# Attention and two MLP layers on one core: the second head's q and k operands of the first pair written in place by GpSimd, and the v load put behind the hot parts

### What is the reference?

```python
# attention: B, H, S, D = 2, 8, 768, 64; proj is 64 x 6
q_bits = (einsum('bhsd,dk->bhsk', q, proj) > 0)      # the same for k
mask = q_bucket[:, :, :, None] == k_bucket[:, :, None, :]
scores = where(mask, (1 / sqrt(D)) * q @ k.T, -1e9)
attn = softmax(scores)
x = (attn @ v).transpose(0, 2, 1, 3).reshape(B * S, H * D)      # 1536 x 512
# two MLP layers, d_ff = 2048
h = x @ w_in;  x = (P(h) / (Q(h) + 1e-6)) @ w_out      # P, Q: polynomials in h
h = x @ w_in2; out = (h - tanh(h)) @ w_out2
```

### What was edited?

For pair 0, GpSimd no longer splits q and k of both heads into the staging tiles. It writes the high parts of the second head's q and k into `opA[1]` and `opB[1]` and the low parts into `opB[1]`, on the partitions where the transfers put them, and counts them on a new semaphore `t_op1`. The sync engine's `copy_split(0, 1)` is left out, and `ops1` starts at 128, as `ops0` does. TensorE waits for `t_op1` before the first scores of the second head, and ScalarE before it overwrites the transposed q and k of pair 0. In `sync_att`, `load_v` of the next pair is issued behind the first head's `copy_hot` instead of ahead of it, for all pairs that have a next one.

```diff
-                "t_hi_q", "t_hi_k", "t_hi_kb", "t_lo"]
+                "t_hi_q", "t_hi_k", "t_hi_kb", "t_lo", "t_op1"]
...
-        FIRST_PAIR = {"aux": AUX_USES, "aux_act": AUX_ACT, "aux_dve": AUX_DVE}
+        FIRST_PAIR = {"aux": AUX_USES, "aux_act": AUX_ACT, "aux_dve": AUX_DVE, "hi": 2, "lo": 2}
... pe_att
+                if first and n + AHEAD == T:
+                    eng.wait_ge(loads["t_op1"], 6)
                 if n + AHEAD < TILES or not last:
                     pe_scores(eng, p, n + AHEAD)
... act_att
                 if first and n < 2:
+                    eng.wait_ge(loads["t_op1"], 3 * n + 3)
                     act_turned(eng, 1, n, 0)
... pool_first
+            mine = slice(D, 2 * D)
             for x in range(2):
+                hi_at = mine if x == 0 else slice(0, D)
+                lo_at = slice(0, D) if x == 0 else mine
                 eng.wait_ge(loads[("t_q", "t_k")[x]], 2)
-                pool_split_qk(eng, 0, x)
+                eng.tensor_copy(opA[1][x][mine, :], turned[x][mine, :]).then_inc(loads["t_op1"], 1)
+                eng.wait_ge(loads["t_op1"], 3 * x + 1)
+                eng.tensor_copy(opB[1][x][hi_at, :], turned[x][mine, :]).then_inc(loads["t_op1"], 1)
+                eng.wait_ge(loads["t_op1"], 3 * x + 2)
+                eng.tensor_tensor(opB[1][x][lo_at, :], turned[x][mine, :],
+                                  opA[1][x][mine, :].bitcast(F32), ALU.subtract
+                                  ).then_inc(loads["t_op1"], 1)
+                eng.wait_ge(loads["t_op1"], 3 * x + 3)
             pool_split_v(eng, 0, 0)
... sync_att
                     copy_split(p + 1, 0)
                     scale_out(p, 0)
+                    copy_hot(p + 1, 0)
                     load_v(p + 1)
-                    copy_hot(p + 1, 0)
                     scale_in(p, 0)
... sync engine, ahead of the pairs
                 eng.sem_inc(loads["ops0"], 128)
-                eng.sem_inc(loads["ops1"], 32)
-                copy_split(0, 1)
+                eng.sem_inc(loads["ops1"], 128)
                 sync_att(0)
```

### Where does the old version spend its time?

One profiled execution on the slowest core, in us unless ns is written; L12 is line 12 of the kernel. 1 busy time (PEld: TensorE's weight loads), 2 busy tenths in 40 slices (PEclk: granted clock), 3 DMA queues, 4 the chain that ended last, 5 costly groups with the idle time before them and its releaser, 6 DMA issues.

```text
span 792.9 us, 11860 instructions
## 1 busy us (share of the span) xinstructions
PE 771.3 (97%) x3840; PEld 645.7 (81%) x3840; DVE 554.0 (70%) x894; ACT 476.0 (60%) x922; POOL 127.3 (16%) x112
## 2 busy tenths in 40 slices
PE   5979999999999999999999999999999999999998
PEld 3879899989998777877888888888888888888886
DVE  4859999999997999999888988965432322223222
ACT  5859889888887778887666767654432222222221
POOL 5334533543548200000000000000000000000000
PEclk9989999999999999999999999999999999999999
DMA  5766768768563520000000032330000100001001
GB/s 116 157 167 154 163 163 175 172 152 175 120 171 114 159 94 0 1 2 1 0 1 15 26 107 83 103 92 3 0 1 1 53 1 1 0 1 54 0 1 54
DMA packets 64603, 56.54 MB, mean 71 GB/s; under 512 B 31664, under 2 KB 50352, under 8 KB 64560
## 3 DMA queue, kind: packets, MB, share of 16 engines
q1 hardware_dynamic: 62848, 55.52, 28.4%
q10 hardware_dynamic: 1712, 0.46, 0.3%
HBM read 29.57 MB, written 3.19 MB: 41 GB/s over the span
## 4 chain that ended last, share of the span: by engine, by line
PE 75%; DVE 16%; issue 3%; DMA 2%; POOL 2%; SPq 1%; ACT 1%; DVEq 0%; POOLq 0%; ACTq 0%
PE acc L722 28%; PE h_ps L693 27%; PE slot L232 5%; PE turn_ps L354 5%; PE pv_ps L314 4%; PE pv_ps L316 3%; DVE sqr L828 2%; DVE row_min L505 2%; DVE pol L849 2%; DVE pol L841 1%; DVE pt_lo L552 1%; DVE pol L860 1%; DVE pol L835 1%; DVE wout_lo L889 1%; DVE g_lo L873 1%
## 5 line engine op out<-in xcount | busy, mean ns | idle before, releaser
L693 PE MATMUL h_ps<-x_hi,win_lo 128*128 128x512 f32 x384 | 151.6, 395 | 0.0
L693 PE MATMUL h_ps<-x_lo,win_hi 128*128 128x512 f32 x384 | 151.4, 394 | 0.0
L693 PE MATMUL h_ps<-x_hi,win_hi 128*128 128x512 f32 x384 | 151.2, 394 | 0.0
L743 ACT ACTIVATE g_hi<-pol 128x512 fp32r<-128x512 f32 x96 | 60.8, 634 | 129.5 <-PE acc L722 105.2
L873 DVE TENSOR_TENSOR g_lo<-pol,g_hi 128x512 fp32r<-128x512 f32 x96 | 65.9, 687 | 101.2 <-ACT g_hi L743 101.0
L552 DVE TENSOR_TENSOR pt_lo<-turn_ps,pt_hi 128x384 fp32r<-128x384 f32 x192 | 98.0, 551 | 11.2 <-ACT pt_hi L457 9.6
L457 ACT ACTIVATE pt_hi<-turn_ps 128x384 fp32r<-128x384 f32 x192 | 84.0, 490 | 23.7 <-PE turn_ps L354 22.7
L505 DVE TENSOR_REDUCE row_min<-slot 128x1 f32<-128x768 f32 x96 | 90.7, 944 | 7.1 <-PE slot L232 7.1
L433 ACT ACTIVATE E<-slot,row_min 128x768 f32<-128x768 f32 x96 | 87.3, 909 | 2.8 <-DVE row_min L505 2.8
L693 PEld LDWEIGHTS h_ps<-x_lo,win_hi 128*128 128x128 f32 x384 | 72.2, 188 | 17.0
L693 PEld LDWEIGHTS h_ps<-x_hi,win_hi 128*128 128x128 f32 x384 | 72.2, 188 | 16.7
(11 more groups left out here) (105 smaller groups left out, 1364.9 us busy)
## 6 DMA issues: line engine op xcount, KB each, us to landing
win_raw<-in_moe_w_in SPq DMA_DIRECT2D x32, 256.0 KB, 3.1
wout_raw<-in_moe_w_out SPq DMA_DIRECT2D x32, 256.0 KB, 2.8
q_nat<-in_q SPq DMA_DIRECT2D x16, 192.0 KB, 3.5
v_nat<-in_v SPq DMA_DIRECT2D x8, 384.0 KB, 5.4
scale<-softmax_scale SPq DMA_DIRECT2D x16, 192.0 KB, 3.3
qA<-q_hi SPq DMA_DIRECT2D x15, 192.0 KB, 2.5
qB<-q_hi SPq DMA_DIRECT2D x15, 192.0 KB, 2.9
qB<-q_lo SPq DMA_DIRECT2D x15, 192.0 KB, 3.2
```

The source lines that it names most:

```text
L693: mm = eng.matmul(h_ps[t % 4][:, :], w[:, ws], columns(x, kt, c), start=kt + n == 0, stop=kt == KT - 1 and n == 2)
L743: eng.activation(g_hi[:, t % TEMPS, :], pol[:, t % TEMPS, :], ACT.Copy).then_inc(mlp_sems["g_hi"], 1)
```

### What were the times without the change?

| what | value |
|---|---|
| median of 3 runs | 793.03 us |
| the profiled execution's own time | 794.7 us |
| its span in the profile | 792.9 us |
| TensorE matmuls, busy | 771.3 us (97%) |
| VectorE, busy | 554.0 us (70%) |
| ScalarE, busy | 476.0 us (60%) |
| GpSimd, busy | 127.3 us (16%) |
| mean granted TensorE clock | 0.993 of full speed |

### Faster or slower?

Faster: a run takes 0.6% less time than it did.

| | before | after |
|---|---|---|
| median | 792.81 us (790.8 to 794.87, 9 runs) | 786.84 us (786.67 to 789.63, 9 runs) |
| the profiled execution's own time | 794.7 us | 786.77 us |
| its span | 792.9 us | 784.9 us |
| TensorE matmuls, busy | 771.3 us | 766.8 us (98%) |

The ratio of the times is 0.994, with a 95% interval of 0.9923 to 0.9957, so the change brings 4.8 us (3.4 to 6.1). The ratio goes by the means of the nine executions, 792.52 and 787.67 us; the medians lie 6.0 us apart.

A forecast was written before the change was run, and what follows sets the result against it. The prediction took TensorE, busy for 97% of the span, to bound the kernel. A stall worth 4.18 + 2.71 = 6.9 us was taken off 793.0, giving 786.1 us, with a range from 783.6 to 789.6.

The forecast's parts named there:

- The main cause: First scores of pair 1: TensorE idles 4.18 us until k's hot part lands, then returns slower; removing this saves 6.9 us.
- the sum: Whole kernel: 793.0 us less the 6.9 us stall gives 786.1 us.
- The chain that made the transfer late: GpSimd's split of pair 1 idles until 26.12 us for pair 0's transfers; without them it begins at about 22.
- The timing of the new work: GpSimd's in-place writes run 12.6 to about 20.4 us; k's hot part is issued at about 35.3, landing near 39.
- the earlier split and the v load: Pair 1: six copies end some 4 us sooner, and no v load precedes k's hot part, landing before 40.9 us.
- the term that failed: Stall at pair 1's first scores: 4.18 us idle plus 2.71 us slower return (7.34 against 4.63), worth 6.9 us.

### Why was the prediction right in its cause, near in its time, and too large in its gain?

**The main cause.** The changed kernel is faster because TensorE no longer stands idle for 4.18 us at the first scores of pair 1, waiting for the hot part of k, and no longer comes back at half clock. In the profile before, those scores began at 45.09 us and the dot products behind them at 52.43; after, at 39.83 and 44.45. The rest of the kernel took 740.5 and 740.4 us. With the stall put back into the changed kernel by hand (2.51 us of idle time in its profile) the time was 792.29 us, that of the kernel before.

**The time: near, and in part by luck.** The measured 786.84 us lie 0.7 us above the predicted 786.1. But the changed kernel's time has levels more than 1 us apart, and two further measurements gave medians of 788.69 and 788.27 us, more than 2 us above the prediction. And the sum took a saving read from an execution of 794.7 us off a median of 793.0.

**The chain that made the transfer late: right.** The prediction said that GpSimd's split of pair 1 starts late because it waits for pair 0's transfers to leave the staging tiles, and that everything behind it is shifted by that. The split began at 21.50 us instead of 26.12. When it was held back by hand in the changed kernel, with those six transfers still left out and the v load ahead again, the stall returned (3.31 us in the profile, 794.21 us in the median), and the chain from split to issue was 12.5 us, as long as before (12.6). With the split not held and all else alike the kernel took 787.81 us. So it is the sooner start that helped; the shortened queue may have brought 1 us or somewhat more behind the issue (4.7 us to landing, against 5.7 to 6.3).

**The timing of the new work: right.** GpSimd's in-place writes were reckoned from 12.6 to 20.4 us and ran from 12.47 to 19.8; the issue of the hot part of k was put at 35.3 us, held by ScalarE's work, and came at 34.77. No wait for the new writes showed up in the profile.

**Both halves, one deadline: not said.** The prediction named the earlier split and the v load as if both were needed. With the in-place writes alone the kernel took 787.81 us and the transfer landed 1 us early; with the v load moved alone it took 789.04 us. In the kernel before, the load of 384 KB ahead had cost the hot part 3.3 us: 6.3 us from issue to landing, against 2.97 us without it. In the changed kernel the same order cost it 1.4 us (4.0 against 2.6), so it is no fixed price. The Trainium skill, "DMA: Bandwidth & Descriptors", section "Queues, rings and completion order", says that on each DMA engine descriptors are consumed in ring order, and that the semaphore increment of a transfer lands only after every earlier write from that engine. By that rule the smaller transfer waits out the larger one ahead of it, and the trace before agrees: v landed at 43.7 us and the hot part at 45.0.

**A second wait, missed.** The second head's operands were ready too late as well: where the start was fast (TensorE at its full clock from 13 to 21 us), it waited 0.50 us for them at 25.95 us, and those scores began 0.96 us later than in the changed kernel. In the profile used for the prediction this wait did not show, since a partly slow start had delayed TensorE by 0.7 us.

**The size of the gain: the term that failed.** The stall was priced at 4.18 + 2.71 = 6.9 us. The measured gain was 4.8 us (3.4 to 6.1), and 6.9 lies outside that. For the profile that it was read from the price holds: that profile and the one after are 8.0 us apart, of which 6.9 are the stall and the slower stretch. What failed is that one profile was taken for all executions, with the 2.71 us as a fixed cost. Two things make the gain less.

- The clock's fall costs the kernel before a different sum in each execution. In the profile, the stretch behind the stall (pair 1's first scores to the next dot products) took 7.34 us with the granted clock at 0.50, and 6.01 us in another profile after 3.64 us of idle time. With the idle time filled by matmuls it took 4.69 us, at a clock of 1.00, although VectorE and ScalarE had run dry as before (1.10 and 1.69 us busy in the 4 us ahead, against 1.12 and 1.71), so the clock is the cause and not the refilling of those two. Over 63 executions of the kernel before, 23 spans were at most 790.0 us, 15 between that and 791.8, and 25 above. Landing at 45.0, plus 4.6 at full clock, plus 740.4 gives 790.0; with 7.3 it gives 792.7. The prediction rested on a profile near the top (792.9). The lowest spans go down to 788.3 us, so the transfer must land sooner than 45.0 in some executions; none of them has a profile.
- The waits had hidden another loss. In some executions TensorE runs at the lower clock near 13 to 20 us, which puts it 2.0 us late (7 of 21 spans of the changed kernel were 786.9 to 787.0 us). The changed kernel pays it: spans of 784.9 and 786.9 us, dot products behind pair 1's first scores at 44.45 and 46.45. The kernel before seems to have got it back in its waits for transfers near 26 and 45 us. With 17 matmuls put into TensorE's idle gaps of the start, the changed kernel stayed within 784.8 to 785.7 us in 12 executions, while the same fills made the kernel before no faster (794.13 us, ratio 1.0021). And with the v load moved alone, where only the wait near 26 us is left in full, two executions at the mean clock of that start (0.996) were 0.9 to 1.4 us longer than three others (787.7 and 787.8 against 786.4 to 786.8), and not 2.0. This is an inference from spans and a few profiles, as most executions have no trace.

The Trainium skill, "TensorE: Matmul & The Clock Gate", section "What's actually happening", knows the two levels of 1.2 and 2.4 GHz and warns that how much of a start runs at the lower one differs from run to run. The profiles agree: the granted clock from 13 to 17 us was 1.00 in one execution of the changed kernel and 0.61 in another.

**What stays open.** Three of 21 executions of the changed kernel had a span of 787.7 to 787.8 us at a mean clock of 0.999 or 1.0. None of them was profiled, but one profile suggests what delays them. Where GpSimd's split of pair 1 was held back, TensorE's scores at 20.75 us took 0.99 us, where they took 0.60 us in the changed kernel with a fast start, and the first dot products came at 25.57 instead of 22.72 us, 2.85 us late (0.5 us of it at the first scores already). Yet the granted clock is recorded as 1.00 there:

```profile
17.00:21.00 4.00, 3.44 (x14) 3.37 (x15) 2.19 (x3) 2.49 (x7) 3.65 (x4) 1.00 0.00 0
...
20.75 0.99 PE L232 MATMUL slot<-kA,qA 128*128 128x384 f32 x2
...
20.58 0.60 PE L232 MATMUL slot<-kA,qA 128*128 128x384 f32 x2
```

(The first two lines are from that profile, the third from the changed kernel's.) So a slow start can be there though the recorded clock doesn't show it, and the mean clock of an execution doesn't rule it out.

Why the filled start left the kernel before with no execution below 791.4 us isn't settled either. A longer wait for transfers at 26 us (1.24 us) was in its profile. Another reading is that a slow start shortens the stall and sometimes spares the kernel before the fall of the clock behind it. Of its 23 spans of at most 790.0 us, 11 had a mean clock of 0.995 or 0.996, as the changed kernel had with its slow start, and 12 had 1.0; all 12 with the filled start had at most 0.998. No profile shows such an execution.

### What carries over to other kernels?

A stall on a transfer that the waiting engine does not pace is a point at which the timeline is set afresh: it can swallow delays ahead of it, up to its own length, and these come back when it is taken away. So price a stall by the gap between two fixed moments of the kernel, over several executions, and look for what the engine loses ahead of it. Put small transfers with a deadline ahead of large ones without one, and check first whether that cheap change meets the deadline alone.

### What did the runs show of the hardware that was not expected?

- An idle time of 2.51 us of TensorE was enough to bring the lower clock: the stretch behind it took 6.19 us instead of 4.62, and the granted clock was 0.80 over the 4 us from 45 us on.
- Matmuls whose result nobody reads kept the clock up. 17 of them, in gaps in which TensorE was idle anyway, narrowed the changed kernel's times from a range of 786.8 to 788.8 us to one of 786.6 to 787.5 us, measured side by side. 24 of them in the place of the stall kept the clock at 1.00 in the profile but saved nothing in the median (792.67 us). A likely reason, not shown by a trace: they also run when TensorE is late and would have caught up.
- The same transfer of 192 KB took from 2.6 to 6.3 us from issue to landing, with different transfers ahead of it in the queue: 2.6 and 2.97 us without the 384 KB of v, and 4.0, 4.2, 4.7, 5.7, 5.8 and 6.3 us with them.
